# Router scores with y as the stationary operand, and the low half of w1 as pairs of 64-row matmuls

### What is the reference?

```python
def _moe_ref(x, w_skip, w_gate, w1, w2):
    do_compute = x @ w_skip > 0
    xc = x[do_compute]
    ...  # probs = softmax(xc @ w_gate), e_idx its argmax, gate_w its top value
    for e in range(E):
        mask = e_idx == e
        h = np.maximum(xc[mask] @ w1[e], 0.0)
        y[mask] = gate_w[mask, None] * (h @ w2[e])
    out[do_compute] = xc + y

def _moe2_ref(x, w_gate, w_output_gate, w1, w2):
    ...  # routing as above, eom = sigmoid(x @ w_output_gate)
    for e in range(E):
        mask = e_idx == e
        h = np.maximum(x[mask] @ w1[e], 0.0)
        out[mask] = gate_w[mask, None] * eom[mask, e, None] * (h @ w2[e])
```

### What was edited?

The eight matmuls of the term (w1l, second half, xB) of a tile are replaced by eight matmuls over 64 partitions each, issued ahead of all others of the tile. They read a new tile, xC, which holds the high part of features 128 to 191 in both halves of the partitions; matmuls on partitions 0 to 63 and 64 to 127 alternate and write to different banks. The product of the two low parts, which the old term held too, is gone. ScalarE copies xC and the low 64 partitions of xB, three copies instead of two. The scores of y are computed with y as the stationary operand and the router as the moving one, so that they come out token by token, and the transposed scores with their ScalarE copy and their transposes go away.

```diff
-                    nc.scalar.copy(xB[:], bank[5][:, T:2 * T]).then_inc(s["x_high"], 1)
+                    nc.scalar.copy(xC[:], bank[5][:, T:2 * T]).then_inc(s["x_high"], 1)
+                    nc.scalar.copy(xB[0:64, :], bank[5][0:64, T:2 * T]).then_inc(s["x_high"], 1)
...
-                def score_copy(r):
-                    act.wait_ge(s["scoresT"], r + 1)
-                    nc.scalar.copy(score2T[:], bank[7][0:2 * E, 0:T]).then_inc(s["scoresT_copied"], 1)
...
-                    dve.wait_ge(s["x_high"], n * 2 + 2)
+                    dve.wait_ge(s["x_high"], n * 3 + 3)
                     nc.vector.tensor_tensor(xAl[:], bank[5][:, 0:T], xAh[:].bitcast(F32), ALU.subtract)
-                    nc.vector.tensor_tensor(xB[64:128, :], bank[5][64:128, T:2 * T], xB[64:128, :].bitcast(F32),
+                    nc.vector.tensor_tensor(xB[64:128, :], bank[5][64:128, T:2 * T], xC[64:128, :].bitcast(F32),
                                             ALU.subtract).then_inc(s["xT_ready"], 1)
...
-                def scoresT(r):
+                def scores(r):
 
                     pe.wait_ge(s["yT_copied"], r * 2 + 3)
                     pe.wait_ge(s["slots"], r + 1)
-                    o = bank[7][0:2 * E, 0:T]
-                    nc.tensor.matmul(o, routerA[:, 1 + E:NR], yT[:, 0, :], start=True, stop=False)
-                    nc.tensor.matmul(o, routerB[:, 1 + E:NR], yT[0:DB, 1, :], start=False, stop=True
-                                     ).then_inc(s["scoresT"], 1)
-
-                def scores(r):
-
-                    pe.wait_ge(s["scoresT_copied"], r + 1)
-                    settle(pe)
                     for h in range(SUB):
-                        last = nc.tensor.transpose(LG2[:, h, :], score2T[:, h * 128:(h + 1) * 128],
-                                                   ident[0:2 * E, 0:2 * E])
+                        t = slice(h * 128, (h + 1) * 128)
+                        nc.tensor.matmul(LG2[:, h, :], yT[:, 0, t], routerA[:, 1 + E:NR], start=True, stop=False)
+                        last = nc.tensor.matmul(LG2[:, h, :], yT[0:DB, 1, t], routerB[:, 1 + E:NR],
+                                                start=False, stop=True)
                     last.then_inc(s["scores"], 1)
...
                             pe.wait_ge(s["xT_ready"], g + 2)
+                            for c in range(0, PAIRS, 2):
+                                for u in range(2):
+                                    for rows_at in range(2):
+                                        k0, at = slice(rows_at * 64, rows_at * 64 + 64), 2 * (c + rows_at) + u
+                                        nc.tensor.matmul(bank[c + rows_at][:, u * T:(u + 1) * T],
+                                                         w1l[k0, par, 1, at * 128:(at + 1) * 128], xC[k0, :],
+                                                         start=(u == 0), stop=False, skip_group_check=True)
                             for c in range(PAIRS):
                                 for u in range(2):
                                     f = slice((2 * c + u) * 128, (2 * c + u + 1) * 128)
                                     o = bank[c][:, u * T:(u + 1) * T]
-                                    terms = ((w1h, 0, xAh), (w1h, 0, xAl), (w1l, 0, xAh), (w1h, 1, xB), (w1l, 1, xB))
+                                    terms = ((w1h, 0, xAh), (w1h, 0, xAl), (w1l, 0, xAh), (w1h, 1, xB))
                                     for i, (w, half_, xs) in enumerate(terms):
-                                        last = nc.tensor.matmul(o, w[:, par, half_, f], xs[:],
-                                                                start=(i == 0), stop=(i == 4))
+                                        last = nc.tensor.matmul(o, w[:, par, half_, f], xs[:], start=False,
+                                                                stop=(i == 3), skip_group_check=True)
                                 last.then_inc(s["h_ready"], 1)
                                 if m == 0 and c == 1:
                                     transpose_y(g)
-                                if m == 0 and c == 2:
-                                    scoresT(g)
```

More of the change, by code:

```diff
@@ L141, in program @@
         xAh, xAl = (sb(n, [128, T], F32R) for n in ("xAh", "xAl"))
-        xB = sb("xB", [128, T], F32R)
+        xB, xC = (sb(n, [128, T], F32R) for n in ("xB", "xC"))
         hh, hl = (sb(n, [128, FC, T], F32R) for n in ("hh", "hl"))
@@ L146, in program @@
         s_rows = sb("s_rows", [128, SUB, ROW])
-        score2T = sb("score2T", [2 * E, T])
         yT = sb("yT", [128, 2, T])
@@ L171, in program @@
         names = ("prep_in", "keep_in", "x_trans", "xT_ready", "x_high", "h_ready", "h_high", "h_low",
-                 "y_ready", "yrows_ready", "yT_ready", "yT_copied", "scoresT", "scoresT_copied", "scores", "z",
+                 "y_ready", "yrows_ready", "yT_ready", "yT_copied", "scores", "z",
                  "e", "hot", "rank", "slots", "y_part", "copied", "sent", "step")
@@ L598, in _ @@
                             for c in range(PAIRS):
-                                if c == 3 and m == 0:
-                                    score_copy(g)
                                 act.wait_ge(s["h_ready"], g * PAIRS + (c + 1))
@@ L622, in _ @@
                     yT_copy(n)
-                    score_copy(n)
                     exp(n)
@@ L1130, in _ @@
                     transpose_y(n)
-                    scoresT(n)
                     scores(n)
```

### Where does the old version spend its time?

One profiled execution on the slowest core, in us unless ns is written; L12 is line 12 of the kernel. 1 busy time (PEld: TensorE's weight loads), 2 busy tenths in 40 slices (PEclk: granted clock), 3 DMA queues, 4 the chain that ended last, 5 costly groups with the idle time before them and its releaser, 6 DMA issues.

```text
span 1202.7 us, 30773 instructions
## 1 busy us (share of the span) xinstructions
PE 1153.7 (96%) x8570; PEld 1050.5 (87%) x8571; DVE 654.5 (54%) x2070; ACT 495.1 (41%) x1129; POOL 401.5 (33%) x435
## 2 busy tenths in 40 slices
PE   7999984999999999999979999999999999999997
PEld 5656553989898989898879999999999999999997
DVE  2555544677777777777744444454544444445443
ACT  2445551243434444444324344443444334344332
POOL 3477776132323232323313122231223223122212
PEclk9999986999999999999979999999999999999999
DMA  6755424332323233333343243333434233222221
GB/s 188 227 149 150 120 76 132 95 109 67 99 68 107 75 100 83 100 94 86 87 126 96 72 110 81 103 88 83 116 84 112 66 99 100 66 62 66 65 72 50
DMA packets 137313, 118.11 MB, mean 98 GB/s; under 512 B 40963, under 2 KB 131977, under 8 KB 137296
## 3 DMA queue, kind: packets, MB, share of 16 engines
q1 hardware_dynamic: 107424, 69.69, 22.3%
q0 software_dynamic: 15328, 27.96, 6.9%
q10 hardware_dynamic: 14544, 20.28, 6.4%
HBM read 86.72 MB, written 33.08 MB: 100 GB/s over the span
## 4 chain that ended last, share of the span: by engine, by line
PE 86%; issue 5%; POOL 4%; DMA 2%; DVE 1%; SPq 1%; ACT 1%; POOLq 0%; DVEq 0%; ACTq 0%
PE bank L1095 36%; PE bank L1113 24%; PE bank L1120 11%; POOL buckets L430 4%; PE bank L1035 2%; PE bank L943 2%; PE bank L1036 2%; PE bank L1055 2%; PE bank L1054 1%; DMA buckets<-rows,slot_i 1%; PE bank L1018 1%; PE bank L1019 1%; PE bank L1063 1%; PE bank L1044 1%; PE bank L1045 1%
## 5 line engine op out<-in xcount | busy, mean ns | idle before, releaser
L1113 PE MATMUL bank<-w,hh 128*128 128x384 f32 x1488 | 449.6, 364 | 0.0
L1120 PE MATMUL bank<-w,hl 128*128 128x192 f32 x1488 | 363.8, 255 | 0.0
L807 DVE SCALAR_TENSOR_TENSOR hl<-bank,hh 128x512 fp32r<-128x512 f32 x372 | 252.8, 690 | 162.4 <-ACT hh L602 158.8
L602 ACT ACTIVATE hh<-bank 128x512 fp32r<-128x512 f32 x372 | 220.9, 598 | 198.3 <-PE bank L1095 177.6
L1120 PEld LDWEIGHTS bank<-w,hl 128*128 128x128 f32 x1488 | 283.8, 191 | 0.0
L1113 PEld LDWEIGHTS bank<-w,hh 128*128 128x128 f32 x1488 | 280.7, 189 | 0.0
L456 POOL DMA_INDIRECT out<-y_rows,out_i x120 | 117.3, 977 | 443.4 <-DVE out_i L885 410.4
L1095 PE MATMUL bank<-xAh,w1h 128*128 128x256 f32 x744 | 215.9, 290 | 9.2 <-DVE xB L801 9.2
L1095 PE MATMUL bank<-xB,w1h 128*128 128x256 f32 x744 | 209.1, 281 | 0.0
L1095 PE MATMUL bank<-xB,w1l 128*128 128x256 f32 x744 | 208.9, 281 | 0.0
L1095 PE MATMUL bank<-xAh,w1l 128*128 128x256 f32 x744 | 208.9, 281 | 0.0
(11 more groups left out here) (159 smaller groups left out, 1328.8 us busy)
## 6 DMA issues: line engine op xcount, KB each, us to landing
xprep<-buckets SPq DMA_DIRECT2D x95, 192.0 KB, 2.9
xkeep<-buckets ACTq DMA_DIRECT2D x93, 196.0 KB, 2.6
raw<-w_all SPq DMA_DIRECT2D x56, 192.0 KB
xwin<-x SPq DMA_DIRECT2D x12, 768.0 KB, 6.0
raw<-w_all SPq DMA_DIRECT2D x56, 128.0 KB
raw<-w_all SPq DMA_DIRECT2D x112, 64.0 KB
xprep<-buckets SPq DMA_DIRECT2D x95, 64.0 KB, 2.5
xwin<-x SPq DMA_DIRECT2D x5, 672.0 KB
```

Of the source, the lines that this page charges most:

```text
L602: nc.scalar.activation(hh[:, 2 * c:2 * c + 2, :].rearrange("p c t -> p (c t)"), bank[c][:], ACT.Relu).then_inc(s["h_high"], 1)
L807: nc.vector.scalar_tensor_tensor(hl[:, 2 * c:2 * c + 2, :].rearrange("p c t -> p (c t)"), bank[c][:], 0.0, h, ALU.max, ALU.subtract).then_ ...
L1113: return nc.tensor.matmul(bank[Y[h]][:, 0:2 * D], hh[:, j, t], w2[:, par, j, :, :].rearrange("p a d -> p (a d)"), start=(j == 0), stop=(j ...
L1120: last = nc.tensor.matmul(bank[Y[h]][:, 0:D], hl[:, j, t], w2[:, par, j, 0, :], start=False, stop=False)
```

### What were the times without the change?

| | before |
|---|---|
| median of 3 runs | 1205.73 us |
| profiled execution, its time | 1204.5 us |
| its span | 1202.7 us |
| mean granted TensorE clock | 0.979 |
| TensorE matmul (PE) busy | 1153.7 us, 96% |
| TensorE weight load (PEld) busy | 1050.5 us, 87% |
| VectorE (DVE) busy | 654.5 us, 54% |
| ScalarE (ACT) busy | 495.1 us, 41% |
| GpSimd (POOL) busy | 401.5 us, 33% |
| chain that ended last | PE 86%, issue 5%, POOL 4%, DMA 2%; PE L1095 36%, PE L1113 24%, PE L1120 11% |

### Faster or slower?

Change in run time: -1.6%.

The changed kernel took 1186.16 us (median of 4 runs, 1185.56 to 1188.51) against 1205.76 us before: ratio 0.984 (95% interval 0.983 to 0.985), 19.6 us less. The prediction said 1161 us, 45 us less. The direction is right; less than half of the gain came.

The account below looks back on a forecast made before the run. TensorE, busy 96% of the span, was taken to bound the kernel. 1205.7 - 30 (low half of w1) - 15 (scores) = 1161 us, range 1142 to 1203 us.

Parts of the forecast that it names:

- TensorE sets the end, and what leaves its stream leaves the time: Whole kernel: TensorE, busy 96% of the span, bounds it; cuts to its stream come off the end nearly whole.
- Two 64-row matmuls on different halves run side by side and cost one slot of 0.12 us: Low half of w1, each tile: eight 64-row matmuls run in pairs, four slots remain, 0.47 us saved.
- The opposite case: Low half of w1: 128-column weight loads go one after another, pairs don't overlap; about 1218 us, chance of slower 0.13.
- Going in and out costs 0.15 us a tile: Low half of w1: entering and leaving the 64-row form costs 0.15 us a tile, leaving 30 us net.
- The scores save 15 us: First-layer router matmuls and transposes: 1.38 us replaced by 0.9 us of loads, about 0.45 us x 33 saved.
- The third ScalarE copy costs nothing: ScalarE, each tile: the extra copy of xB, some 0.37 us, falls under the second matmul stage and costs nothing.

### Why the prediction had the direction right and the gain more than twice too large

The main cause: the eight 64-row matmuls take 0.47 us a tile instead of 0.93, as hoped, but TensorE loses 0.39 us each time it goes into and out of the 64-row form. (One visit is two crossings; a slot, 0.117 us, is the distance between the starts of two h matmuls.) That leaves 0.07 us a tile, 6 us in 93 tiles, of the 43 us that the overlap alone would have brought. With the same eight matmuls in two visits instead of one the kernel took 36.0 us longer, 0.387 us for each of the 93 added visits.

- **TensorE sets the end, and what leaves its stream leaves the time.** Right. The layer-1 tile shrank by just the difference of the two groups in the timeline (0.93 - 0.86 us, measured 0.068 us). It holds down to a cut of about 0.7 us in a layer-0 tile: with the group of eight left out altogether (1114.0 us) a layer-1 tile lost the whole 0.86 us, but a layer-0 tile 0.71 us, because TensorE began to wait for VectorE's rows of y, 0.15 us a tile on average.
- **Two 64-row matmuls on different halves run side by side and cost one slot of 0.12 us.** Right. With the group of eight issued twice the kernel took 1228.3 us, and a tile 0.468 us more, 0.117 us a pair; with all eight on one half it took 1230.7 us, 0.49 us more a tile, so the overlap of the halves is real. The opposite case, in which the weight loads queue and nothing overlaps, did not come about.
- **Going in and out costs 0.15 us a tile.** This step failed: the term was mis-sized. Measured: 0.39 us, by the timeline of a group (0.86 us less four slots of 0.117), by the doubled group (0.86 - 0.468) and by the second visit. The forecast took its price from the step in the old timeline where the stream goes over to the router matmuls, 0.21 us instead of 0.12. That step goes to a matmul with 128 rows and 16 columns, so it holds no crossing to 64 rows (a late start of 0.09 us came even without one); and it is one start alone, while half of a crossing lies behind the first matmul of the new form. That half stood some rows further on in the same timeline, where the 64-row router matmuls, 16 columns wide, end. The kernel before, layer 0:

```profile
507.63 0.60 PE L1055 MATMUL bank<-yT,routerB 64*16 64x256 f32 x2
508.17 0.38 PE L1095 MATMUL bank<-xAh,w1h 128*128 128x256 f32 x1
508.39 0.28 PE L1095 MATMUL bank<-xAl,w1h 128*128 128x256 f32 x1
```

The first h matmul takes 0.38 us instead of 0.28, and the second starts 0.22 us after it instead of 0.117: 0.11 us behind the crossing, which the forecast didn't count. Around the group of eight the same stands twice: about 0.09 us late at either border, and 0.11 us more behind the first matmul of either form, which starts together with its own weight load instead of having it done ahead. With 0.39 us for 0.15 the net saving of this part is 6.3 us and not 30.

- **The scores save 15 us.** Nearly right (12.7 us when run alone), but by two errors that cancel. The old form cost more than was taken: counted to where the stream is back at its normal pace, 1.26 us for the router matmuls and 0.37 us for the transposes, 1.63 us and not 1.38. The new form costs 1.25 us and not 0.9: eight loads of 0.11 us are 0.88 us, and the rest is again the crossing between 128 and 64 rows, which was left out of this term altogether. By its own terms the forecast would be 1.38 - 0.9 = 0.48 us a tile, taken as 0.45. With zeros in the missing 64 rows, so that all four score matmuls have 128, the kernel took 12.8 us less, 1173.3 us.
- **The third ScalarE copy costs nothing.** Right: layer 1, where ScalarE's busy time grew from 236 to 254 us, got shorter. The old term moved to the head of the tile took 1193.6 us, against 1192.8 us in its old place, so the new position of the term took nothing back either.
- **The forecast range**, 1142 to 1203 us, held the time, but by its width: nothing in the sum gives 1186 us. The one opposite case that was priced, no overlap at all, lies outside the range at 1218 us (1220 by its own terms, 1205.7 + 14). What came was another case, full overlap and dear crossings, which the prediction had not priced.

The Trainium skill, "TensorEngine Tiling (Array Packing)", Key Properties, says that different tiles of the array work in parallel and that a change of tiling mode drains TensorE. The runs agree with the first. For the second they show a price, if 64 rows count as another mode: 0.39 us for a visit, both crossings together. That the array empties at a crossing is not seen in the profile, only the late starts. "TensorE: Matmul & The Clock Gate", The mechanism, says that matmuls never pass one another in start or end. The kernel with four matmuls on one half and then four on the other doesn't fit that: it took 1186.4 us, as with alternating halves, and two matmuls were under way from the group's start. The profile doesn't name the half of a record, so that one passes another is inferred from the time and from the one-half kernel, in which only one was under way.

What stays open: the 0.39 us is read off the timeline as twice about 0.09 us of late start and twice about 0.11 us of a weight load that isn't done ahead, but no run took these apart. Nor did one show why a crossing costs only 0.10 us around the score matmuls: there even the padded form goes at the pace of its weight loads, 0.22 us for two, so a load that isn't done ahead may cost nothing more. Running the whole h stage in the 64-row form, to avoid the crossings, wasn't tried: both halves would add into the same bank, and the kernel with four and four in a row suggests that they keep no order between them.

### What carries over to other kernels?

Matmuls over 64 partitions on the two halves do double the rate, but price the visit: here 0.39 us, worth 3.3 full slots of 0.117 us, so that a group of eight was barely worth while (0.86 us against 0.93) and a group of four is a loss (0.62 us against 0.47). Gather all of them into one visit, and where a short contraction stands alone among full ones, pad it with zeros to 128 partitions, which cost no time on TensorE and saved 12.8 us here. When a cost is read off a timeline at a change of form, take a row where that very form changes, count to where the old pace is back, not to the next start, and apply it wherever the form changes.

### What did the runs show of the hardware?

- The order in which the 64-row matmuls of the two halves are written didn't matter up to four in a row: 1186.4 us against 1186.2 us.
- A crossing between 128 and 64 rows cost 0.2 us among matmuls with 256 moving columns and 0.10 us among fp32 matmuls with 16.
- A 64-row matmul on one half costs a whole slot (0.49 us more for eight on one half): the gain is the overlap alone.
- Zero rows made a group of matmuls faster: four fp32 matmuls with 16 moving columns took about 0.22 us each with 128 rows throughout and about 0.32 us where 128 and 64 rows alternated.
